# A retention, ELU and SoLU kernel: its first four attention chunks rebuilt, with products of zeros between them

### Which function is being tuned?

```python
# attention: q, k, v are (4, 8, 768, 64); then w_in 512x2048, w_out 2048x512; then 512x1024, 1024x512
gamma = 1.0 - 2.0 ** (-5.0 - np.arange(H))
scale = 1.0 / np.sqrt(D)
for t in range(S):
    state = gamma * state + outer(k[:, :, t], v[:, :, t])
    y[:, :, t] = scale * q[:, :, t] @ state
x = y.transpose(0, 2, 1, 3).reshape(B * S, H * D)     # 3072 x 512
h = x @ w_in
x = where(h > 0, h, exp(min(h, 0)) - 1) @ w_out
h = x @ w_in2
solu = h * softmax(h)
out = (layernorm(solu) * g_ln) @ w_out2
```

### What does the change do?

The front gets a fourth place for tiles (`tile3`, in the half of x_hi that block 1 uses), so its four chunks load without waiting. Its key-value products go to banks 6 and 7. `attend` is split in `key_values` and `values`, and in the front the key-value products come before the scores of the next chunk. The state is kept twice, read from one and written to the other, and its update is taken out of `attended`. 38 products of zeros, 512 columns each, are put between the steps of the front. The order of the weight loads and of VectorE's work in the front is changed with it.

```diff
--- before.py
+++ after.py
@@ -59,7 +59,7 @@
         TILES_AT = region(SLOTS * UT * 4)
         A_AT = region(H * C * 4)
         QDEC_AT = region(HH * C * 4)
-        STATE_AT = region(HH * D * 4)
+        STATE_AT = region(2 * HH * D * 4)
         STATE_SUM_AT = region(HH * D * 4)
         CAUSAL_AT = region(C * 4)
         STATS_AT = region(192)
@@ -89,9 +89,12 @@
 
         tiles = place("tiles", SLOTS * UT, f32, TILES_AT)[:, :].rearrange("p (s c) -> p s c", s=SLOTS)
 
+        tile3 = place("tile3", UT, f32, XH_AT + KD * TB * 4)
         A = [place(f"A{s}", H * C, f32, at)[:, :].rearrange("p (h t) -> p h t", h=H) for s, at in enumerate((A_AT, E_AT))]
         q_decay = place("q_decay", HH * C, f32, QDEC_AT)
-        state = place("state", HH * D, f32, STATE_AT)[:, :].rearrange("p (h c) -> p h c", h=HH)
+        state = place("state", 2 * HH * D, f32, STATE_AT)[:, :].rearrange("p (s h c) -> p s h c", s=2, h=HH)
         state_sum = place("state_sum", HH * D, f32, STATE_SUM_AT)[:, :].rearrange("p (h c) -> p h c", h=HH)
         causal = place("causal", C, f32, CAUSAL_AT)
 
@@ -129,7 +133,17 @@
             return ps[:, att_bank(n):att_bank(n) + 2, 0:2 * C].rearrange("p b (k t) -> p b k t", k=2)
 
         def ps_kv(n):
-            return ps[:, att_bank(n) + 1, 2 * C:4 * C].rearrange("p (h c) -> p h c", h=HH)
+            return ps[:, 6 + n % 2 if n < CB else 3, 2 * C:4 * C].rearrange("p (h c) -> p h c", h=HH)
+        def slot(n):
+            return n if n < CB else (n - 1) % SLOTS
+        def tile_of(n):
+            return tile3[:, :] if slot(n) == SLOTS else tiles[:, slot(n), :]
+        def loads(n):
+            return 1 if n < CB else (n - 1) // SLOTS + 1
 
         def rows(h):
             return slice(D * (h // HH), D * (h // HH) + D)
@@ -212,17 +227,14 @@
 
         @block.sync
         def _(sp):
-            def load_qk(n):
-                sp.dma_start(tiles[:, n % SLOTS, 0:1024], units[n, :, 0:1024]).then_inc(qk_in[n % SLOTS], 16)
-
-            def load_kv(n):
-                sp.dma_start(tiles[:, n % SLOTS, 1024:UT], units[n, :, 1024:UT]).then_inc(kv_in[n % SLOTS], 16)
-
             def load_chunk(n):
-                if n >= SLOTS:
-                    sp.wait_ge(chunk_done, n - SLOTS + 1)
-                load_qk(n)
-                load_kv(n)
+                if n >= CB:
+                    gone = n - 4 if n < CB + SLOTS else n - SLOTS
+                    sp.wait_ge(chunk_done, gone + 1)
+                    sp.wait_ge(kv_done, states(gone + 1))
+                sp.dma_start(tile_of(n)[:, 0:1024], units[n, :, 0:1024]).then_inc(qk_in[slot(n)], 16)
+                sp.dma_start(tile_of(n)[:, 1024:UT], units[n, :, 1024:UT]).then_inc(kv_in[slot(n)], 16)
 
             def load_weights(n):
                 sp.dma_start(w_raw[:, n, :], w1[:, n, :]).then_inc(w_raw_in[n], 16)
@@ -234,21 +246,25 @@
                     sp.dma_start(x2_dram[j * CB + i, :, :].rearrange("p (k t) -> p k t", k=KD),
                                  x2[:, j % 2, :, i * C:(i + 1) * C]).then_inc(x2_stored, 16)
 
-            load_chunk(0)
+            for n in range(CB - 1):
+                load_chunk(n)
             load_weights(0)
-            load_chunk(1)
+            load_chunk(CB - 1)
+            load_weights(1)
             load_weights(NF1)
-            load_chunk(2)
-            load_weights(1)
-            load_chunk(3)
+            load_weights(2)
             load_weights(NF1 + 1)
+            load_weights(NF1 + 2)
             load_chunk(4)
-            for f in range(2, 6):
+            for f in range(3, 6):
                 load_weights(f)
                 load_weights(NF1 + f)
             load_chunk(5)
             for f in range(6, NF1):
                 load_weights(f)
+                if f == NF1 - 1:
+                    sp.wait_ge(chunk_done, CB)
                 load_weights(NF1 + f)
             sp.dma_start(gln_sb[:, :], g_ln).then_inc(gln_in, 16)
             sp.dma_start(ident[:, :], tables[:, T_IDENT:T_IDENT + P]).then_inc(gln_in, 16)
@@ -371,21 +387,33 @@
                 if before >= 0:
 
                     pe.wait_ge(att_lo, before + 1)
-                    pe.wait_ge(state_done, states(before + 1))
-                tile = tiles[:, n % SLOTS, :]
-                qt, kt = tile[:, QT], tile[:, KT]
+                if n >= CB:
+                    pe.wait_ge(state_done, states(n))
+                qt, kt = tile_of(n)[:, QT], tile_of(n)[:, KT]
                 for hh in range(HH):
                     for h in (hh, HH + hh):
                         c = slice(hh * C, hh * C + C)
                         last = nc.tensor.matmul(ps_scores(n, h), kt[rows(h), c], qt[rows(h), c], start=True, stop=True)
                 last.then_inc(scores_done, 1)
 
-            def attend(n):
+            def key_values(n):
+                pe.wait_ge(v_decayed, n + 1)
+                if 2 <= n < CB:
+                    pe.wait_ge(state_done, states(n - 1))
+                k, v = tile_of(n)[:, KN], tile_of(n)[:, VN]
+                for hh in range(HH):
+                    for h in (hh, HH + hh):
+                        one = slice(h * D, (h + 1) * D)
+                        last = nc.tensor.matmul(ps_kv(n)[rows(h), hh, :], k[:, one], v[:, one], start=True, stop=True,
+                                                skip_group_check=True)
+                last.then_inc(kv_done, 1)
+            def values(n):
                 c = n % NC
-                tile = tiles[:, n % SLOTS, :]
-                qt, k, v = tile[:, QT], tile[:, KN], tile[:, VN]
+                qt, v = tile_of(n)[:, QT], tile_of(n)[:, VN]
                 masked_scores = A[1 if n < CB and n % 2 else 0]
                 pe.wait_ge(masked, n + 1)
+                pe.wait_ge(v_decayed, n + 1)
                 if c > 0:
                     pe.wait_ge(state_done, states(n))
                     for pair in range(2):
@@ -393,18 +421,11 @@
                             for odd in range(2):
                                 h = HH * half + 2 * pair + odd
                                 hh = h % HH
-                                nc.tensor.matmul(ps_y(n, h), state[rows(h), hh, :], qt[rows(h), hh * C:hh * C + C],
+                                nc.tensor.matmul(ps_y(n, h), state[rows(h), n % 2, hh, :], qt[rows(h), hh * C:hh * C + C],
                                                  start=(pair == 0), stop=False, skip_group_check=True)
-                pe.wait_ge(v_decayed, n + 1)
                 for h in range(H):
                     last = nc.tensor.matmul(ps_y(n, h), v[:, h * D:(h + 1) * D], masked_scores[:, h, :],
                                             start=(c == 0 and h % HH < 2), stop=True, skip_group_check=True)
-                if c < NC - 1:
-                    for hh in range(HH):
-                        for h in (hh, HH + hh):
-                            one = slice(h * D, (h + 1) * D)
-                            last = nc.tensor.matmul(ps_kv(n)[rows(h), hh, :], k[:, one], v[:, one], start=True, stop=True,
-                                                    skip_group_check=True)
                 last.then_inc(chunk_done, 1)
 
             def up(j, f):
@@ -463,11 +484,20 @@
             pe.wait_ge(warm_zeroed, 1)
             for _ in range(WARM):
                 nc.tensor.matmul(ps[:, 7, :], warm[:, 0:P], warm[:, :], start=True, stop=True)
+            def keep_busy(count):
+                for _ in range(count):
+                    nc.tensor.matmul(ps[:, 0, :], warm[:, 0:P], warm[:, :], start=True, stop=True)
             scores(0)
             for n in range(CB):
+                keep_busy(2)
+                key_values(n)
                 if n + 1 < CB:
+                    keep_busy(6)
                     scores(n + 1)
-                attend(n)
+                keep_busy(3)
+                values(n)
 
             for j in range(NB):
                 up(j, 0)
@@ -480,7 +510,9 @@
                         if f % 4 == 0:
                             scores(n)
                         if f % 4 == 1:
-                            attend(n)
+                            values(n)
+                            if n % NC < NC - 1:
+                                key_values(n)
                     elif f == NF1 - 2:
                         pe.wait_ge(w3_lo, KD)
                         solu_up(0, 0, 0, first_hi, first_lo)
@@ -565,13 +597,26 @@
                 dve.wait_ge(att_hi, n + 1)
                 nc.vector.tensor_tensor(block_cols(x_lo, n), ps_y_all(n), block_cols(x_hi, n).bitcast(f32), ALU.subtract)\
                     .then_inc(att_lo, 1)
+            def update_state(n):
+                if n % NC == NC - 1:
+                    return
+                dve.wait_ge(kv_done, states(n + 1))
+                if n > 0:
+                    dve.wait_ge(chunk_done, n)
+                if n >= CB:
+                    dve.wait_ge(att_hi, n + 1)
+                old, new = state[:, n % 2, :, :], state[:, (n + 1) % 2, :, :]
```

(37 more changed lines are left out.)

### What did one profiled run look like?

The page is one execution under the profiler, slowest core; times in us unless marked ns, Lnnn a source line. Parts: engine busy times, 40 slices in busy tenths (PEclk is TensorE's granted clock), DMA queues, the critical chain, the costliest instruction groups (busy, mean ns, idle before and its releaser), DMA issues.

```text
span 914.0 us, 12713 instructions
## 1 busy us (share of the span) xinstructions
PE 898.0 (98%) x5070; PEld 735.4 (80%) x5070; DVE 408.3 (45%) x712; ACT 304.0 (33%) x509; POOL 116.5 (13%) x106
## 2 busy tenths in 40 slices
PE   6899999999999999999999999999999999999998
PEld 4788888888888888888888888887888888888887
DVE  2655534223333334232333322256865555665663
ACT  1445424223333233332332333354222222222222
POOL 4221102001111102110110000122111111111110
PEclk9899999999999999999999999999999999999999
DMA  7921104100311113110300020313011111111110
GB/s 258 385 112 47 47 1 138 47 25 23 93 47 48 47 42 98 47 47 1 106 33 1 1 70 0 116 47 93 24 46 46 46 46 46 46 46 46 46 34 35
DMA packets 33675, 57.65 MB, mean 63 GB/s; under 512 B 3040, under 2 KB 15584, under 8 KB 33632
## 3 DMA queue, kind: packets, MB, share of 16 engines
q1 hardware_dynamic: 33056, 56.70, 18.3%
q10 hardware_dynamic: 576, 0.33, 0.1%
HBM read 44.44 MB, written 12.58 MB: 62 GB/s over the span
## 4 chain that ended last, share of the span: by engine, by line
PE 95%; DVE 2%; issue 1%; DMA 1%; POOL 1%; ACT 0%; ACTq 0%; DVEq 0%; POOLq 0%
PE ps L443 10%; PE ps L447 10%; PE ps L444 10%; PE ps L421 10%; PE ps L422 10%; PE ps L427 10%; PE ps L507 5%; PE ps L509 5%; PE ps L508 5%; PE ps L458 4%; PE ps L460 4%; PE ps L459 4%; PE ps L400 3%; PE ps L380 3%; PE ps L495 2%; PE ps L396 1%
## 5 line engine op out<-in xcount | busy, mean ns | idle before, releaser
L443 PE MATMUL ps<-g_hi,w_hi 128*128 128x512 f32 x384 | 154.2, 401 | 0.0
L421 PE MATMUL ps<-x_hi,w_hi 128*128 128x512 f32 x384 | 149.6, 390 | 0.7 <-ACT x_hi L727 0.7
L606 DVE TENSOR_TENSOR g_lo<-e,g_hi 128x512 fp32r<-128x512 f32 x96 | 74.2, 773 | 170.4 <-ACT g_hi L754 170.1
L447 PE MATMUL ps<-g_lo,w_hi 128*128 128x512 f32 x384 | 150.2, 391 | 0.0
L444 PE MATMUL ps<-g_hi,w_lo 128*128 128x512 f32 x384 | 149.9, 390 | 0.0
L422 PE MATMUL ps<-x_hi,w_lo 128*128 128x512 f32 x384 | 149.7, 390 | 0.0
L601 DVE SCALAR_TENSOR_TENSOR e<-e,ps 128x512 f32<-128x512 f32 x96 | 65.8, 685 | 141.8 <-ACT e L748 141.6
L754 ACT ACTIVATE g_hi<-e 128x512 fp32r<-128x512 f32 x96 | 60.7, 632 | 198.4 <-PE ps L447 187.9
L746 ACT ACTIVATE e<-ps 128x512 f32<-128x512 f32 x96 | 57.3, 597 | 149.5 <-PE ps L427 148.8
L427 PE MATMUL ps<-x_lo,w_hi 128*128 128x512 f32 x384 | 102.6, 389 | 0.0
L443 PEld LDWEIGHTS ps<-g_hi,w_hi 128*128 128x128 f32 x384 | 72.1, 188 | 17.8 <-issue 0.7
(11 more groups left out here) (72 smaller groups left out, 1072.6 us busy)
## 6 DMA issues: line engine op xcount, KB each, us to landing
tiles<-units_dram SPq DMA_DIRECT2D x48, 512.0 KB, 4.5
w_raw<-w_dram SPq DMA_DIRECT2D x32, 256.0 KB, 8.4
x_between<-x SPq DMA_DIRECT2D x24, 256.0 KB, 2.7
x_tile<-x_between SPq DMA_DIRECT2D x24, 256.0 KB, 2.7
out_dram<-y_sb SPq DMA_DIRECT2D x24, 256.0 KB, 2.0
w_raw<-w_in_dram SPq DMA_DIRECT2D x4, 512.0 KB, 5.2
w_raw<-w_out_dram SPq DMA_DIRECT2D x4, 512.0 KB, 3.3
q_decay<-tables_dram ACTq DMA_DIRECT2D x1, 256.0 KB, 5.0
```

The source lines that it names most:

```text
L421: nc.tensor.matmul(bank, hi, x_hi[:, j % 2, k, :], start=(k == 0), stop=False)
L443: nc.tensor.matmul(ps[:, 4 + m, :], hi, g_hi[:, f % 2, :], start=(f == 0), stop=False)
L447: last = nc.tensor.matmul(ps[:, 4 + m, :], hi, g_lo[:, f % 2, :], start=False, stop=(f == NF1 - 1))
L606: nc.vector.tensor_tensor(g_lo[:, f % 2, :], e[:, f % 2, :], g_hi[:, f % 2, :].bitcast(f32), ALU.subtract)\
```

### How long did it take before?

| what | value |
|---|---|
| time, median of 3 (lowest to highest) | 917.2 us (915.71 to 919.0) |
| the profiled execution: its own time, its span | 915.79 us, 914.0 us |
| PE, DVE, ACT, POOL busy over the span | 898.0, 408.3, 304.0, 116.5 us |
| first score product, first expert product start | 7.34 us, 34.40 us |
| PE busy in 10 to 20, 20 to 30, 30 to 40, 40 to 50 us | 6.82, 5.44, 9.26, 10.00 us |
| granted clock in the same four | 0.84, 0.82, 0.83, 1.00 |
| DMA share in the same four | 0.75, 0.81, 1.05, 0.98 |
| DVE: mask; x_lo; state_sum; state of a chunk | 1.22; 0.69; 0.41; 0.42 us |
| ACT: x_hi; POOL: decay of q; decay of v | 0.60; 1.26; 1.04 us |

### What did the forecast say?

TensorE was taken to bound the kernel, so only the front could change: 10.0 + 11.0 + 8.3 + 0.7 us put the first expert product at about 30.0 us. Saving 4.4 us, cut to 3.9, gave 913.3 us, range 910.8 to 916.0.

### What happened to the run time?

Run time went down by 0.55%.

The changed kernel took 913.36 us (median of 7, 913.21 to 913.74). The kernel before, run beside it, took 918.99 us (median of 7, 915.71 to 920.43). The ratio is 0.9945, with a 95% interval of 0.993 to 0.9961: faster by 3.6 to 6.4 us, or 5.6 us by the medians. The changed kernel's runs lie within 0.5 us of each other, those of the kernel before within 4.7 us.

The account below looks back on a forecast made before the run.

Parts of the forecast that it names:

- Only the time ahead of the first expert product can change: Whole span: TensorE is busy nearly throughout, and behind the first expert product, at 34.40 us before, every block's products stay the same.
- The change takes the state update off the chain: Front: key-value products run ahead of the next chunk's scores, into own banks, and the state update overlaps them; no separate size.
- The zeros bring the clock to its upper level: Front: clock of 0.82 to 0.84 stretched values to about 1.9 us; with 38 zeros, products were counted at full clock.
- The way to a slower kernel that was named: Front: zeros fail to raise the clock, 38 cost 16 us, time about 921 us; chance of slower by over 0.3% 0.07.
- The sum to the first expert product: Front: 10.0 us start, 11.0 us chunk products, 8.3 us zeros, 0.7 us copy; first expert product at about 30.0 us.
- half a microsecond put aside: Front: allowance for a first stretch still at a lower clock and for semaphore latencies; cuts the saving from 4.4 to 3.9 us.
- The first key-value products: Start of the front: they wait for the decay of v, 8.96 + 1.04 = 10.0 us.
- The 36 zeros on the path: Front, on TensorE: 38 zeros at 0.23 us each, two done by 10.0 us; the 36 left cost 8.3 us.
- The chunk products: Front, four chunks on TensorE: 12.1 us at full clock, less 1.1 us for the first scores, leaving 11.0 us.
- the copy to x_hi: End of the front: copying chunk 3 takes 0.7 us ahead of the first expert product.
- From the sum to the time: Whole kernel: 4.4 us sooner, less half a microsecond, makes a saving of 3.9 us, to 913.3 us.

### Why was the prediction right, and which of its terms were not?

The main cause of the measured outcome: ahead of the first expert product most of TensorE's idle time and all of its half-clock time are gone, and this is worth more than the zeros put in their place cost. Between the two traces, idle time from 10 us on fell by 6.5 us, the chunk products by 4.2 us, and the zeros added 8.3 us: 2.4 us less in all.

Runs with one part each say what the parts are worth by the medians. The old front with the same 38 zeros laid into its waits, and nothing rebuilt, took 911.3 us against 917.55 us: 6.2 us for the clock, since the waits stayed as long (4.7 us between the two traces, as the one before is of a quick execution). The rebuilt front without any zeros took 909.31 us, and 908.47 us in the run whose clock was 1.000. Against the 911.3 us this is 2.8 us for the shorter chain at the full clock. The changed kernel has both and took 913.36 us: once the rebuild has closed the waits, the zeros find little to fill and stand on the path, 4.05 us more than without them (medians), 4.9 us more than at an equal clock. So the rebuild alone and the zeros alone each gained more than the two together.

**Only the time ahead of the first expert product can change.** Right. From the start of that product to the end, the kernel before needs 879.6 us, the changed kernel 879.5 us, the old front with zeros 879.6 us and the changed kernel with twice the zeros 879.6 us. Only the two fastest fronts need more, 880.8 us (rebuilt, no zeros) and 881.2 us (rebuilt, nine zeros in its first wait): TensorE then waits 0.9 and 1.3 us for VectorE's ELU a few microseconds in.

**The change takes the state update off the chain.** Right, and it needs the early key-value products for it. With them behind the values again, no zeros and all else as rebuilt, the kernel took 918.59 us, as slow as before. VectorE's order was still the one that counts on early products, so what they bring without it is not shown.

**The zeros bring the clock to its upper level.** Right. The granted clock from 10 us to the first expert product is 0.79 before and 1.00 after, and a chunk's values take 1.02 us in the changed kernel's chain where the chain before had 1.90 us. The way to a slower kernel that was named, zeros at 0.42 us each (the opening ones, 5.72 us for 14, are 0.41 us each) and a clock that stays low, did not come: they took 0.23 to 0.27 us with the end of their group. With 19 zeros instead of 38 the clock was 0.83 between 10 and 20 us in the trace, so zeros as such do not ensure it. "The default state is throttled, and activity releases the throttle", says the Trainium skill (TensorE: Matmul & The Clock Gate, What's actually happening); if products of zeros count as activity, the rule fits these traces, with a granted clock of 1.00 in every stretch of the front with all 38 of them. The same page gives N / 2.4 + 2.5 ns as the isolated gap of a matmul of N columns at the full clock (Back-to-back issue gap), an estimate of 216 ns for 512 columns, and about 131 ns for a sustained stream of weight loads and matmuls. Here zeros stood in a row, each with its weight load, and doubling them showed 0.215 us for each one added, so the first figure is the one that this case bears out.

**The sum to the first expert product.** It said that the first expert product starts at 30.0 us, or 30.5 us with half a microsecond put aside; measured were 31.98 us, so this is the step that was mis-sized. Three terms were low. The first key-value products started at 10.76 us and not 10.0 us, as the decay of v waited for its table, which lands 0.7 us later behind the chunk loads that were moved forward. The 36 zeros on the path took 8.82 us in the chain (with four short gaps between their records) and not 8.3 us: at 0.215 us each they are 7.7 us, and the ends of ten groups add about 0.1 us each. The chunk products took 31.31 - 10.76 - 8.82 = 11.73 us and not 11.0 us; a chunk's key-value products take 0.61 to 0.69 us between other work, where 0.47 us, the part in the chain of the kernel before, had been counted. 10.76 + 8.82 + 11.73 + 0.67 for the copy to x_hi make 31.98 us.

**From the sum to the time.** It took 3.9 us off the median of 917.2 us and got 913.3 us, where 913.36 us was measured. That close a hit is luck: two errors of about 1.5 us cancel. The traces show a saving of 2.4 us, not 3.9 us. And the trace read for the sum was of an execution of 915.79 us, nearly the fastest of the kernel before, while the 3.9 us were taken off a median of 917.2 us, 1.4 us higher. Beside the changed kernel the median was 918.99 us. The other executions seem to have longer slow stretches to lose, though only this quick one was seen in a trace: of 27 executions of the kernel before in the later comparisons, those with a mean clock of 0.994 took 915.2 to 915.8 us, those with 0.987 took 920.25 to 920.6 us. The prediction set a saving from one fast execution against a median, and did not see that the change also takes away this spread.

### What carries over to other kernels?

In this kernel, zeros that keep the clock up paid inside a wait that was there anyway, and cost about their own length on the path. Shorten the chain first, then measure which waits are left, and size the zeros to those: here 9 in one wait gave 908.43 us, none gave 909.31 us, and 38 spread over the front gave 913.36 us. When executions of one kernel spread by several microseconds at different mean clocks, a sum read from one profile has to be set against that execution's own time, and the clock's share in the others added.

### What did the runs show of the hardware that was not expected?

- Slow stretches came behind short waits, but not behind each of them. The granted clock was about 0.50 for some microseconds in the rebuilt front behind a wait of 2.27 us, with late key-value products behind 3.40, 2.42 and 2.82 us, and in the kernel before soon behind 1.91 us. In that last kernel the scores behind a wait of 2.77 us still took 1.16 us, at a clock of 1.00, and with late key-value products the values behind a last wait of 2.12 us took their full-clock 1.09 us. With nine zeros in the first wait of the rebuilt front and two waits of 1.05 us left, all 4 runs stayed at 0.999 to 1.000 and within 0.12 us. What the waits have to be for the clock to fall was not measured.
- The mean clock of an execution goes with its time. Between 0.994 and 0.987, the kernel before lost about 5 us; in between the order is not strict (916.05 us at 0.992, 917.2 to 917.6 us at 0.993). The line through these two ends, carried on to 1.000, gives about 911.3 us, an estimate that the clock's rounding to 0.001 makes uncertain by about 1 us. The old front with zeros, at 1.000, measured 911.3 us.
- A front at the full clock is repeatable: kernels whose clock was 0.999 to 1.000 in every run spread by 0.1 to 0.5 us, the kernel before by 4.7 to 5.2 us.
